# Layer norm's 1/std taken at the MLP's output, and another order of the head

**Trace summary.** How to read it: one execution, slowest core, us unless ns; L and a number is a source line. 1 busy time by engine, 2 the same in 40 slices (tenths; PEclk the granted TensorE clock), 3 DMA queues, 4 the chain that set the end, 5 groups by cost and what they waited for, 6 DMA issues and landing times.

```text
span 529.0 us, 8605 instructions
## 1 busy us (share of the span) xinstructions
PE 521.6 (99%) x3342; PEld 478.3 (90%) x3342; DVE 253.0 (48%) x654; ACT 169.2 (32%) x431; POOL 183.5 (35%) x165
## 2 busy tenths in 40 slices
PE   8999999999999999999999999999999999999997
PEld 7699799888988999989998899898899999999997
DVE  7855657556565462222322223345665488125054
ACT  6654344433543421111102111455745431000010
POOL 6693300000000000992002400133699797462600
PEclk9999999999999999999999999999999999999999
DMA  7773134220320000243000300000032222433102
GB/s 225 241 265 85 29 130 153 84 90 1 89 67 21 0 1 1 79 142 99 0 1 0 90 0 1 0 2 0 1 89 61 61 89 63 147 90 115 35 31 89
DMA packets 24809, 36.65 MB, mean 69 GB/s; under 512 B 2240, under 2 KB 17600, under 8 KB 24768
## 3 DMA queue, kind: packets, MB, share of 16 engines
q1 hardware_dynamic: 24768, 36.09, 22.2%
HBM read 32.94 MB, written 3.15 MB: 68 GB/s over the span
## 4 chain that ended last, share of the span: by engine, by line
PE 96%; DVE 2%; DMA 1%; issue 1%; SPq 0%; ACT 0%; DVEq 0%; ACTq 0%
PE bank L1597 19%; PE bank L1214 13%; PE bank L1232 12%; PE bank L1000 12%; PE bank L981 12%; PE bank L1615 6%; PE bank L1447 6%; PE bank L604 4%; PE bank L563 4%; PE bank L584 3%; PE bank L1457 1%; PE bank L890 1%; PE bank L530 1%; DMA k_sb<-kcols 1%; PE bank L961 1%
## 5 line engine op out<-in xcount | busy, mean ns | idle before, releaser
L981 PE MATMUL bank<-xnT,w1h 128*128 128x256 f32 x368 | 69.9, 289 | 0.0
L1214 PE MATMUL bank<-xnT,w1h 128*128 128x384 f32 x256 | 65.2, 335 | 0.0
L1597 PE MATMUL bank<-ring_h,z_hi 128*128 128x384 f32 x192 | 64.6, 337 | 0.0
L1597 PE MATMUL bank<-ring_h,z_lo 128*128 128x384 f32 x192 | 64.2, 334 | 0.0
L1597 PE MATMUL bank<-ring_l,z_hi 128*128 128x384 f32 x192 | 64.1, 334 | 0.0
L981 PEld LDWEIGHTS bank<-xnT,w1h 128*128 128x128 f32 x368 | 57.2, 191 | 2.3 <-issue 1.7
L1359 POOL TENSOR_TENSOR trig<-x,trig 128x512 f32<-128x512 f32 x24 | 32.5, 1377 | 66.4 <-ACT trig L1406 66.4
L981 PE MATMUL bank<-xnT,w1l 128*128 128x256 f32 x184 | 51.9, 282 | 0.0
L882 POOL TENSOR_TENSOR rstd<-rtmp,minus_half 128x2 f32<-128x2 f32 x6 | 4.2, 698 | 137.5 <-DVE rtmp L853 137.4
L512 ACT ACTIVATE sp_buf<-sp_buf,row_max 128x232 f32<-128x232 f32 (+1 forms) x96 | 44.3, 465 | 9.9 <-DVE row_max L456 9.9
L1214 PEld LDWEIGHTS bank<-xnT,w1h 128*128 128x128 f32 x256 | 46.4, 188 | 0.6
(11 more groups left out here) (133 smaller groups left out, 1112.2 us busy)
## 6 DMA issues: line engine op xcount, KB each, us to landing
raw<-wtokT SPq DMA_DIRECT2D x24, 384.0 KB, 3.2
raw<-w SPq DMA_DIRECT2D x8, 1024.0 KB, 6.0
v_sb<-vwin SPq DMA_DIRECT2D x16, 256.0 KB, 2.8
q_sb<-qT SPq DMA_DIRECT2D x24, 128.0 KB, 3.4
outT<-out_sb SPq DMA_DIRECT2D x16, 192.0 KB, 1.9
k_sb<-kcols SPq DMA_DIRECT2D x16, 184.0 KB, 3.7
v_sb<-vwin SPq DMA_DIRECT2D x8, 192.0 KB, 4.1
k_sb<-kcols SPq DMA_DIRECT2D x8, 132.0 KB, 3.9
```

The costliest lines, as they stand in the source:

```text
L981: last = nc.tensor.matmul(bank_of(n)[:, 0:AN], wt[q][:, d, f * P:(f + 1) * P], xnT[:, AT * c:AT * c + AT, low, d, :], start=d == 0 and m = ...
L1214: last = nc.tensor.matmul(h_bank[f % 2][:, 0:CN], wt[slot][:, d, fs], tokens(low, d), start=first, stop=(d == DC - 1 and wt is w1l))
L1597: last = nc.tensor.matmul(bank, zt[b][:, s, r, ds], wt[j % RING][:, r, :], start=(s == 0 and r == 0 and m == 0), stop=(s == TILES - 1 and ...
```

**Timings so far.**

- time, median of 3 runs: 530.94 us (530.76 to 531.2)
- the profiled execution: 530.76 us, span 529.0 us
- TensorE matmul busy: 521.6 us, 99%
- VectorE, ScalarE, GpSimd busy: 253.0 us (48%), 169.2 us (32%), 183.5 us (35%)
- granted TensorE clock, mean: 1.0
- chain that ended last: TensorE 96%, VectorE 2%, DMA 1%, issue 1%
- TensorE's waits, largest: 1.1 us for xn, 1.0 us at the start, 0.9 us for the first keys

**Reference program.**

```python
# 1. attention, 8 heads of 64: each query sees the keys 0..7 and the last 96
a = exp(scores - max); a = a / (sum(a) + 1e-9)
x = matmul(a, v)                                   # heads side by side
# 2. layer norm and MLP, 512 -> 2048 -> 512
mu, var = mean(x), mean((x - mu) ** 2)
xn = (x - mu) / sqrt(var + 1e-6) * g_ln
x = x + maximum(xn @ w_ch1, 0) @ w_ch2
# 3. rotation by angles x @ w_theta, mixing over positions, channel MLP
```

**Modification.**

- Layer norm's factor 1/std is positive and the same for a whole row, so it commutes with the ReLU: the rows are only centred (x - mean) before the MLP, and each row's 1/std multiplies the MLP's output in the instruction that adds it to x.
- The root and its Newton step, before on GpSimd (power) and VectorE (three small steps), are six steps on GpSimd alone; in the first group GpSimd also makes another split of the weights before them.
- Blocks 2 and 3 compute probabilities times values with queries as the output's partitions, straight into the layout of x; before, the output was transposed, copied by ScalarE and transposed back.
- The head's order changes on all engines: block 4's transposes and inverse go behind the third MLP step, six warm matmuls become two, the x write of block 1 goes behind block 3's probabilities. Blocks 4 to 11 have their products and scores at MLP steps 8, 16, 26 and 36 in place of 6, 14, 24 and 34.
- The first transposed rows and hidden tiles take other PSUM banks.

```diff
-WARM = (7, 2, 6)
+WARM = (7, 2, 2)
+        BY_QUERIES = 2
...
-        ATTEND_AT = {6: 4, 14: 6, **{place_at(k, (0, 0, 10, 0)): k for k in range(8, BLOCKS, 2)}}
+        FIRST_ATTENDS = {8: 4, 16: 6, 26: 8, 36: 10}
+        FIRST_TRANSPOSES = {3: 4, 7: 5, 12: 6, 14: 7, 20: 8, 23: 9, 30: 10, 33: 11}
+        ATTEND_AT = {**FIRST_ATTENDS, **{place_at(k, (0, 0, 10, 0)): k for k in range(2 + FIRST_ATTENDS[max(FIRST_ATTENDS)], BLOCKS, 2)}}
-        TRANSPOSE_AT = {5: 5, 10: 6, 12: 7, **{place_at(k, (-6, -3, 4, 7)): k for k in range(8, BLOCKS)}}
+        TRANSPOSE_AT = {**FIRST_TRANSPOSES, **{place_at(k, (-6, -3, 4, 7)): k for k in range(1 + FIRST_TRANSPOSES[max(FIRST_TRANSPOSES)], BLOCKS)}}
-        SECOND_EXPS_AT[1] = 5
...
+            load_v(3)
             load_raw(sp, 0)
-            load_v(3)
...
+        def attend_by_queries(pe, k, part=(0, 1)):
+            t, s = place(k)[1], k % SLOTS
+            pe.wait_ge(v_loaded[s], 16 * (k // SLOTS + 1))
+            pe.wait_ge(x_written, k - 1)
+            for u in [unit_order(k)[n] for n in part]:
+                chunks = key_chunks(k, u)
+                pe.wait_ge(probsT_copied[u], k + 1)
+                for h in range(2):
+                    o = AN + u * P + DH * h
+                    for c, (c0, rows) in enumerate(chunks):
+                        last = nc.tensor.matmul(o_bank(k)[:, o:o + DH], probsT[0:rows, k % 2, u, h, c * P:(c + 1) * P],
+                                                v_sb[0:rows, s, value_chunk(t, u, c), DH * h:DH * (h + 1)],
+                                                start=(c == 0), stop=(c == len(chunks) - 1))
+            if part[-1] == 1:
+                last.then_inc(attnT_ready, 1)
...
-            split_raw(pool, 0, (0, 1, 2))
+            split_raw(pool, 0, (0, 1))
+            pool.wait_ge(norm.xc_ready, AT)
+            split_raw(pool, 0, (2, 3))
             norm_root(pool, 0)
-            pool.wait_ge(norm.xn_ready, AT)
-            split_raw(pool, 0, (3,))
             split_raw(pool, 1)
             split_raw(pool, 2)
...
-        def norm_scale(dve, c, us=range(AT)):
-            dve.wait_ge(norm.newton_step, 3 * c + 3)
+        def norm_centre(dve, c, us=range(AT)):
+            dve.wait_ge(norm.mean_ready, c + 1)
...
                 nc.vector.tensor_scalar(
-                    xn[:, u, :] ..., mean_var[:, t0 + u, 0:1], rstd[:, t0 + u:t0 + u + 1], ALU.subtract, ALU.mult)
+                    xc[:, u, :] ..., mean_var[:, t0 + u, 0:1], None, ALU.subtract)
...
         def norm_root(pool, c):
+            pool.wait_ge(norm.mean_ready, c + 1)
+            step(nc.gpsimd.tensor_scalar(v, mean_var[:, t0:t0 + AT, 1], LN_EPS, None, ALU.add))
+            step(nc.gpsimd.tensor_tensor(r, v, minus_half[:, :], ALU.pow))
+            step(nc.gpsimd.tensor_tensor(w, v, r, ALU.mult))
+            step(nc.gpsimd.tensor_tensor(w, w, r, ALU.mult))
+            step(nc.gpsimd.tensor_scalar(w, w, -0.5, 1.5, ALU.mult, ALU.add))
+            nc.gpsimd.tensor_tensor(r, r, w, ALU.mult).then_inc(norm.rstd_ready, 1)
...
-                nc.vector.tensor_tensor(tile, bank_of(n) ..., tile, ALU.add)
+                nc.vector.scalar_tensor_tensor(tile, bank_of(n) ..., rstd[:, c * AT + i:c * AT + i + 1], tile,
+                                               ALU.mult, ALU.add)
...                                                  # TensorE, head
-            transpose_back(pe, 1)
-            attend(pe, 2)
-            transpose_probs(pe, 3)
-            transpose_back(pe, 2)
-            attend(pe, 3)
+            transpose_probs(pe, 3, (0,))
+            attend_by_queries(pe, 2, (0,))
+            transpose_back(pe, 1)
+            attend_by_queries(pe, 2, (1,))
+            transpose_probs(pe, 3, (1,))
+            attend_by_queries(pe, 3)
             scores(pe, 4, (1,))
-            transpose_back(pe, 3)
             scores(pe, 5)
             keep_busy(WARM[2], banks[5])
-            transpose_probs(pe, 4)
-            transpose_first_xn(pe)
+            transpose_first_xc(pe)
...                                                  # VectorE, head
-            write_x(dve, 1, other)
             masks(dve, 4, (0,))
             copy_probsT(dve, 3)
             invert_den(dve, 3)
+            write_x(dve, 1, other)
             write_x(dve, 2, other)
...
             norm_variance(dve, 0)
+            norm_centre(dve, 0)
             masks(dve, 4, (1,))
-            norm_newton(dve, 0)
-            norm_scale(dve, 0)
-            copy_probsT(dve, 4)
-            masks(dve, 5, (0,))
             for d in range(DC):
                 xnT_low(dve, 0, d)
-            invert_den(dve, 4)
+            masks(dve, 5, (0,))
             masks(dve, 5, (1,))
...                                                  # VectorE, beside the MLP steps
-                if s - 2 in STATS_AT:
-                    norm_newton(dve, STATS_AT[s - 2])
                 for u in range(AT):
-                    if s - 3 - u in STATS_AT:
-                        norm_scale(dve, STATS_AT[s - 3 - u], (u,))
+                    if s - 1 - u in STATS_AT:
+                        norm_centre(dve, STATS_AT[s - 1 - u], (u,))
```

More of the change, by code:

```diff
@@ L174, in program @@
         hTl = placed("hTl", 118, [P, FC, CN], F32R)
-        xn = placed("xn", XN_KB, [P, AT, DM])
+        xc = placed("xc", XN_KB, [P, AT, DM])
         q_loaded = [sem(f"q_loaded{s}") for s in range(SLOTS)]
@@ L526, in transpose_back_pair @@
         def transpose_back_pair(pe, k):
-            pe.wait_ge(attnT_copied, k + 2)
+            pe.wait_ge(attnT_copied, k - BY_QUERIES + 2)
             for j in range(2 * AT):
@@ L593, in attend @@
                 pe.wait_ge(x_written, k - k % 2)
+                if k == PAIRS:
+                    pe.wait_ge(turn_out, hidden_group(0, 0, 1) + 1)
                 if k >= 2 * PAIRS and k % PAIRS == 0:
                     pe.wait_ge(turn_out, turn["group", k // PAIRS - 2, BESIDE] + 1)
-            elif k >= 2:
-                pe.wait_ge(x_written, k - 1)
             o = AN * (k % 2) if k >= PAIRS else 0
@@ L761, in x_tile @@
             return x_tiles[:, b, i // AT, :, i % AT, :]
+        ROOT_STEPS = 5
         CHUNKS = BATCH * HALVES
@@ L778, in program @@
         BESIDE = EARLY_QUARTERS * (FC + AT) - AT
-        FIRST_GROUPS = [("group", 0, 0), ("group", 0, 1)]
+        FIRST_BANKS = [banks[5], banks[5], banks[6], banks[6], banks[7], banks[4]]
         turn_banks, free_at = [], []
         for n, (kind, c, m) in enumerate(turn):
[L782 to L786, removed]
+            if n < len(FIRST_BANKS):
+                bank = FIRST_BANKS[n]
+            elif kind == "group" and m == BESIDE:
+                bank = banks[4]
+            else:
+                bank = turn_bank[sum(b in turn_bank for b in turn_banks[len(FIRST_BANKS):]) % 3]
             users = [i for i, b in enumerate(turn_banks) if b is bank]
-            free_at.append(0 if alone or not users else users[-1] + 1)
+            free_at.append(users[-1] + 1 if n >= len(FIRST_BANKS) and users and bank is not banks[4] else 0)
             turn_banks.append(bank)
@@ L792, in bank_of, with part_of @@
             return turn_banks[n]
+        def part_of(n):
+            return AN * (n % 2) if n < DC else 0
         def wait_for_bank(pe, n):
@@ L811, in early_pool @@
             pool.wait_ge(act_tables, 2)
-            split_raw(pool, 0, (0, 1, 2))
+            split_raw(pool, 0, (0, 1))
+            pool.wait_ge(norm.xc_ready, AT)
+            split_raw(pool, 0, (2, 3))
             norm_root(pool, 0)
-            pool.wait_ge(norm.xn_ready, AT)
-            split_raw(pool, 0, (3,))
             split_raw(pool, 1)
             split_raw(pool, 2)
[L818 to L821, removed]
+            split_raw(pool, 3)
+            for c in range(1, EARLY):
                 norm_root(pool, c)
@@ L879, in norm_root, with step @@
         def norm_root(pool, c):
             t0 = c * AT
[L881 to L885, removed]
+            r, v, w = rstd[:, t0:t0 + AT], rtmp[:, 0, t0:t0 + AT], rtmp[:, 1, t0:t0 + AT]
+            steps = [ROOT_STEPS * c]
+            def step(ins):
+                steps[0] += 1
+                ins.then_inc(norm.root_step, 1)
+                pool.wait_ge(norm.root_step, steps[0])
@@ L886, in transpose_xn, with transpose_xc, transpose_first_xc @@
+        def transpose_xc(pe, c, d):
             n = turn["xT", c, d]
-            pe.wait_ge(norm.xn_ready, AT * (c + 1))
+            pe.wait_ge(norm.xc_ready, AT * (c + 1))
             wait_for_bank(pe, n)
             for u in range(AT):
-                last = nc.tensor.transpose(bank_of(n)[:, u * P:(u + 1) * P], xn[:, u, d * P:(d + 1) * P], ident[:, :])
+                last = nc.tensor.transpose(bank_of(n)[:, u * P:(u + 1) * P], xc[:, u, d * P:(d + 1) * P], ident[:, :])
             last.then_inc(turn_mm, 1)
-        def transpose_first_xn(pe):
+        def transpose_first_xc(pe):
@@ L895, in transpose_first_xn @@
             for u in range(AT):
```

(45 more changed lines are left out.)

34 lines of the change are left out of this document (7 added, 27 removed).

**Effect.** The kernel needs nearly the same time, 0.46% less.

| | before | changed |
|---|---|---|
| median of 6 runs | 531.06 us (530.72 to 531.5) | 528.62 us (528.43 to 528.74) |
| span of the profiled execution | 529.0 us | 526.9 us |
| first product of the MLP starts | 24.59 us | 22.99 us |
| last product of the kernel starts | 525.61 us | 523.51 us |

The ratio is 0.9954, with a 95% interval of 0.9941 to 0.9967: 0.46% faster, or 2.44 us, where 1.6 us were forecast. The 528.62 us lie inside the range of 528.1 to 530.8.

A forecast was written before the change was run, and what follows sets the result against it. TensorE was taken to bound the kernel. From 530.94 us, 2.4 us of earlier MLP start less block 4's transposes (net 1.5) gave 529.4, or 529.3 if part of the later wait goes; range 528.1 to 530.8.

The forecast's parts named there:

- TensorE bounds the kernel, so that only an earlier start of the MLP or a shorter early wait pays: Whole kernel: TensorE busy 521.6 of 529.0 us, its waits short and almost all in the first 60 us.
- Root and Newton leave the chain and the rows come 2.4 us earlier, at 19.9 us: Head, VectorE: centred row at 19.9 us instead of the scaled one at 22.38; root and Newton (20.48 to 22.34) leave.
- The order of VectorE's work that I added up: Head, VectorE almost saturated from 14.7 us: masks, probability copy, inverse, x writes, statistics and semaphores, ending at 19.9 us.
- So the first product moves by 2.4 us, to 22.2: Head, TensorE: the MLP's first product moves from 24.59 to about 22.2 us, 2.4 us earlier.
- Block 4's transposes come back in full, 0.8 to 1.0 us: Behind MLP steps, TensorE: block 4's eight transposes give back 0.8 to 1.0 us, leaving a net 1.5 us.
- The later wait of 1.11 us for the normalized rows stays within 0.7 us of its size: TensorE's later wait for xn: Newton leaves VectorE, but products, x write and statistics come two MLP steps later.
- the sum of 1.6 us: Whole kernel: net 1.5 us from the head, a little more if part of the later wait goes; 529.3 us.
- The strongest way to the other side: GpSimd's pieces come late by about 1 us: Second quarter's weights about 1 us late, second group's centred rows 2 us late: 531.6 us; slower given 0.10.

The follow-up runs named there:

- the last kernel: Changed kernel with 1/std on the rows, power on GpSimd, Newton on VectorE, and the first weight load ahead of block 3's values: 531.96 us, ratio 1.0014.

**Why the prediction was right, and where its steps were not.**

**The outcome.** The changed kernel takes 528.62 us instead of 531.06. The gain has two sources. About half is the end of TensorE's wait of 1.11 us for the second group's rows. In the kernel before, GpSimd's order alone ends it: when all of one split of the weights was put before the second group's root, and nothing else changed, it took 529.73 us, 1.24 us less. In the changed kernel, where the blocks come two steps of the MLP later, it takes the centred rows as well: with 1/std on the rows and GpSimd's new order a wait of 0.91 us stood there. The rest is the earlier start of the MLP, 22.99 instead of 24.59 us, less 0.8 us for block 4's transposes that moved behind it. That start needs two parts of the change together, the centred rows and the new order of the head, and neither brings it alone.

**"TensorE bounds the kernel, so that only an earlier start of the MLP or a shorter early wait pays."** Right. TensorE was busy for 521.6 of 529.0 us, and a shift of the first product came out at the end where nothing else moved: with the first weights loaded earlier it started 0.78 us sooner, and so did the last product of the kernel.

**"Root and Newton leave the chain and the rows come 2.4 us earlier, at 19.9 us."** Nearly: the centring began at 20.05 us instead of 22.38. The order of VectorE's work that I added up was right to 0.15 us.

**"So the first product moves by 2.4 us, to 22.2."** This step failed by 0.8 us; it was 22.99. The sum had the rows at their price before. In the changed kernel the first weights are loaded later, and GpSimd's second subtraction, 19.89 to 21.15 us, runs beside the centring, whose first row took 1.38 us and ended at 21.43; the second took 0.475. With the weights loaded earlier, GpSimd is done before, the two rows take 0.88 us together, and the first product starts at 22.21 us, the number of the forecast. With GpSimd kept still in another way, one piece of its split before the rows instead of two, they took 0.89 us, too.

**"Block 4's transposes come back in full, 0.8 to 1.0 us."** Right: eight transposes at 25.23 us, and the next product 0.79 us behind their start.

**"The later wait of 1.11 us for the normalized rows stays within 0.7 us of its size."** Wrong; it went altogether. The argument was that Newton's steps (53.23 to 55.08 us) leave VectorE but that the blocks come two MLP steps later, and it took those 1.85 us for work of that length. Most of it was a collision: in the kernel before, GpSimd subtracted from 53.76 to 55.06 us, and a Newton step of VectorE on two columns took 1.17 us until just then; without GpSimd beside it, it takes 0.16. The changed kernel lets GpSimd finish its pieces first. That this alone removes the wait in the kernel before, with Newton left on VectorE, is shown by the 529.73 us and its trace. With centred rows the steps at which blocks are placed have no part in it: put back, they gave 528.61 us and no such wait. But that the later steps bring the wait back was a true half of the argument: with 1/std on the rows in the changed kernel it was 0.91 us with GpSimd idle beside Newton. What was missed is that taking off both the collision and the chain leaves nothing to wait for. This error (1.1 us too little gain) and the one before it (0.8 us too much) nearly cancel, and that is luck: without it the sum of 1.6 us would not have come as near to the 2.10 of the traces and the 2.44 of the medians.

**"The strongest way to the other side: GpSimd's pieces come late by about 1 us."** It didn't happen in the changed kernel, but it is real. With the move of 1/std alone in the kernel before, where the six steps on GpSimd stood between its pieces, TensorE waited for 0.98 us for the last pieces, and the kernel took 531.73 us, slower than before by 0.16%, with an interval of 0.07% to 0.25%. The trace, of an execution of 530.9 us, accounts for the gain that was lost and not for the slowing.

**What the algebra is worth.** It depends on what is around it. In the old order of the head, with GpSimd's pieces put first in both, it is worth nothing: 529.71 us against 529.73. The rows were centred 2 us before the scaled ones, and block 4's transposes stood in front of them on TensorE. In the new order, without it, the kernel takes 533.3 us (Newton on VectorE) or 535.3 us (Newton on GpSimd) instead of 528.62. Moving block 4's transposes away leaves TensorE nothing to do until the rows come; with Newton on VectorE that was 2.66 us, and in the profiled execution, the slowest, TensorE then ran at 1.2 GHz from about 22.9 to 29.7 us. The price without the clock is seen with the first weights loaded earlier: executions that kept the clock took 530.9 to 531.5 us with 1/std on the rows, against 527.9 with centred rows, and the traces have 2.06 us of it at the first product and 0.91 at the second group's transposes. In these kernels the new order is good only with the centred rows, and the centred rows only with the new order.

**The products by queries** brought nothing in the changed kernel: with blocks 2 and 3 multiplied as in the kernel before it takes 528.48 us, and the first MLP product starts at 22.76 us instead of 22.99. They bring block 3's x write forward by 0.45 us, and the rows then ran into GpSimd's subtraction for 0.67 us longer (1.78 us for both, instead of 1.11). With the weights loaded earlier they are worth 0.24 us by the traces (22.21 against 22.45 us at the first product), 527.9 against 528.13 in medians whose intervals overlap.

**What stays open.** The lead over the kernel before is 1.90 us at the third group's transposes, 1.98 at the fourth's, 2.06 at the fifth's and 2.10 at the last product. It grows likewise, 1.15 to 1.29 us, in the kernel before with 1/std moved and GpSimd's new order, and hardly (1.47 to 1.49) with that order alone, so it goes with the move of 1/std; by what, no run shows. The changed kernel was not run with GpSimd's old order at the second root, and the six warm matmuls and the PSUM banks were not varied by themselves.

**What to carry to other kernels.**

When VectorE is on the critical path, look at what GpSimd runs in the same microseconds before taking work away from VectorE: moving GpSimd's block of work, or the load that starts it, was worth 1.24 us in one place and 0.7 us in another, for a line or two each. A change that shortens a chain pays only up to the next thing queued in front of its consumer, so cut the chain and clear the queue together; and count what the cleared engine then does, since an idle TensorE can come back at half its clock.

**What the runs showed of the hardware that I had not expected.**

- VectorE and GpSimd hold each other up, and the price can be nearly all of the other's instruction. Centring 128x512 out of SBUF took 0.475 us alone and 1.38 beside a GpSimd subtraction of 1.26; an instruction on two columns took 1.17 us instead of 0.16, and an addition on two columns 1.12, until 21.15 us, when GpSimd's ended at 21.12. Other VectorE work beside the same kind of subtraction kept its time: the statistics of 128x384 took 1.02 us for two, with a subtraction beside them in the changed kernel and in the one before. The other way round, GpSimd's power and the step behind it, on two columns, took 0.98 and 0.33 us while VectorE centred the second group (from 53.76 us, changed kernel), and 0.72 and 0.19 in the first group. The Trainium skill, SBUF — State Buffer, section "SBUF: two separate sides", says that the two engines share a pair of ports, as an exclusive lock held for a whole instruction, taken by whichever starts first of a GpSimd instruction and a VectorE instruction in a two-port mode or with two SBUF inputs. The traces agree in when the slow instructions end, 0.02 to 0.28 us behind GpSimd's; in which mode a VectorE instruction ran, they don't show.
- With 1/std on the rows TensorE fell to 1.2 GHz in or behind its wait for the first rows. By the clock columns of the profiled executions it was low from about 22.9 to 29.7 us with a wait of 2.66 us (until 23.18), from about 25.0 to 28.4 with one of 3.50 (until 24.03), and from about 23.8 to 27.2 with one of 2.07 (until 22.75); the last kernel kept its clock in six of twelve executions. After 0.96 us (changed kernel) and 1.11 us (before) TensorE stayed at 2.4 GHz in the profiled executions. In the kernel with the wait of 2.07 us the executions with the fall took 532.4 to 533.4 us, the others 530.9 to 531.5; the medians of the two lie 1.65 us apart. The Trainium skill, TensorE: Matmul & The Clock Gate, section "Part 1: The HAM clock gate", has these two levels and names idleness as what lowers the clock; the traces agree on both levels, and each of the three falls came with such a wait.
- The product with probabilities as the stationary operand (128 columns) instead of values (64) more than doubled the time of TensorE's weight loads for a block, 1.42 us for twelve instead of 0.64 to 0.67.
